# The last two tiles' rows reach the first expert block by one-hot products instead of a gather

## What was changed

With `LATE = 2`, the one-hot products of row numbers end with the tenth tile, and GpSimd asks for the first block's gather when ten tiles are in DRAM; slots of later tokens point at a row of zeros, `x_all[N]`. The gathered rows are transposed by a product with the identity that adds into PSUM, and the rows of tiles 10 and 11 are added there by products with a 128 x 220 one-hot matrix in f32 (`late_rows`). Two stores of zeros are new: the one row, and 512 KB over the last two tiles' rows in `x_all`, asked for at the third tile. The constants are loaded in three parts instead of two, and `keep_y(0)` no longer waits for the last of them. Slab 2 is asked for beside tile 10, slab 3 right after the last rows. `y_sorted` is cleared in other pieces and partly inside the attention loop. The first block stands ahead of the loop on all compute engines: the block counts are read, and on VectorE the records worked out, after it; the plan is worked out after the first block's split. The products that only keep TensorE busy (`spin`) are fewer.

```diff
@@ SyncE
             def send_rows(t):
                 sp.wait_ge(rows_copied, t + 1)
+                if t == NT - LATE:
+                    sp.wait_ge(zero_row_sent, 32)
                 sp.dma_start(x_all[t * P:(t + 1) * P, :], x_rows[:, t % 4, :]).then_inc(row_sent[t % 4], 16)
...
-            sp.dma_start(k_rows[0], tiles_in[0:P, 2 * BANK:3 * BANK]).then_inc(first_k_landed, 16)
             load_kq(1)
-            sp.dma_start(cst[:, first:], consts[:, first:]).then_inc(const_landed, 16)
+            sp.dma_start(k_rows[0], tiles_in[0:P, 2 * BANK:3 * BANK]).then_inc(first_k_landed, 16)
+            sp.dma_start(cst[:, first:second], consts[:, first:second]).then_inc(odec_landed, 16)
+            sp.dma_start(cst[:, second:], consts[:, second:]).then_inc(const_landed, 16)
...
+            sp.dma_start(x_all[N:N + 1, :].rearrange("o (a b) -> (o a) b", a=8), zero_i[0:8, 0:DM // 8].bitcast(F32)
+                         ).then_inc(zero_row_sent, 16)
             for t in range(NT):
...
                 if t:
                     send_rows(t - 1)
+                if t == NT - 2:
+                    load_slab(2)
...
+                if t == 2:
+                    sp.wait_ge(y_cleared, 1)
+                    sp.dma_start(x_all[N - LATE * P:N, :].rearrange("(p a) d -> p (a d)", p=P),
+                                 y_sorted[:, 14 * BANK:16 * BANK]).then_inc(zero_row_sent, 16)
             send_rows(NT - 1)
-            sp.wait_ge(row_sent[(NT - 1) % 4], 16 * NT // 4)
-            for j in (2, 3):
-                sp.dma_start(stage[:, j, :], slabs[j * P:(j + 1) * P, :]).then_inc(slab_landed[j], 16)
+            load_slab(3)
@@ GpSimd
-            scatter(NT - 2)
-            for i in range(4):
-                pool.wait_ge(row_sent[i], 16 * NT // 4)
-            pool.wait_ge(row_first_ready, 1)
-            gather()
-            scatter(NT - 1)
+            pool.wait_ge(zero_row_sent, 32)
+            for i in range(4):
+                pool.wait_ge(row_sent[i], 16 * len(range(i, NT - LATE, 4)))
+            pool.wait_ge(row_first_ready, 1)
+            gather()
+            scatter(NT - 2)
+            scatter(NT - 1)
+            for i in range(4):
+                pool.wait_ge(row_sent[i], 16 * NT // 4)
@@ ScalarE
+            clear(14, 16)
...
+                if t >= NT - 2:
+                    act.wait_ge(v_scaled, NT - 2)
+                    clear(2 * (t - NT + 2), 2 * (t - NT + 2) + 2)
             copy_rows(NT - 1)
-
+            clear(4, 8)
+            for b in range(2):
+                act.wait_ge(xt_ready, b + 1)
+                nc.scalar.activation(x_hi[:, 2 * b:2 * b + 2, 0:BLOCK], ps_late[:, b], ACT.Copy).then_inc(xt_hi_done, 1)
...
-            for lo in range(0, 16, 4):
-                clear(lo, lo + 4)
+            clear(8, 14)
...
-            split_x(1)
+            moe_block(0, False)
             act.wait_ge(shifted, 1)
             nc.scalar.activation(prob_all[:, :, :], prob_all[:, :, :], ACT.Exp).then_inc(exps_ready, 1)
             act.wait_ge(plan_ready, 1)
...
-            with act.Fori(0, last_i) as i:
+            with act.Fori(1, last_i) as i:
@@ VectorE
             def hot_slots(t):
+                if t >= NT - LATE:
+                    nc.vector.tensor_scalar(hot_late[:, t - NT + LATE, :], const("iota_s")[:, 0:BLOCK],
+                                            slot_all[:, t:t + 1], None, ALU.is_equal).then_inc(late_ready, 1)
+                    return
...
             for t in range(NT):
                 mask(t)
+                if t:
+                    choose(t - 1)
+                if t == NT - 1:
+                    dve.wait_ge(first_ready, 1)
+                    then(nc.vector.reduce_sum(first_sum[:, :], ps_first, AX.X))
+                    nc.vector.tensor_scalar(row_block[:, :], first_sum[:, :], float(N), None, ALU.add
+                                            ).then_inc(row_first_ready, 1)
+                if t >= 8:
+                    split_first(t - 8)
+                if t == 0:
+                    dve.wait_ge(odec_landed, 16)
+                keep_y(t)
                 if t == 0:
                     dve.wait_ge(const_landed, 48)
...
+            for n in (4, 5):
+                split_first(n)
             choose(NT - 1)
             rank_tile(NT - 1)
             hot_slots(NT - 1)
...
+            for n in (6, 7):
+                split_first(n)
+            for b in range(2):
+                dve.wait_ge(xt_hi_done, b + 1)
+                nc.vector.tensor_tensor(x_lo[:, 2 * b:2 * b + 2, 0:BLOCK], ps_late[:, b],
+                                        x_hi[:, 2 * b:2 * b + 2, 0:BLOCK].bitcast(F32), ALU.subtract).then_inc(xt_split, 1)
...
-            for n in range(4, 8):
-                split_first(n)
...
+            moe_block(0, False)
+            records_of_tokens()
+            with dve.Fori(1, last_i) as i:
@@ TensorE
                 scores(t)
-                if t >= 2:
+                if t == NT - 1:
+                    first_rows(t - 2).then_inc(first_ready, 1)
+                elif t >= 2:
                     first_rows(t - 2)
...
+            def late_rows(t):
+                j = t - NT + LATE
+                if j == 0:
+                    pe.wait_ge(masked, 2 * NT)
+                pe.wait_ge(rows_copied, t + 1)
+                pe.wait_ge(late_ready, j + 1)
+                for k in range(KT):
+                    done = nc.tensor.matmul(ps_late[:, k // 2, k % 2, :], x_rows[:, t % 4, k * P:(k + 1) * P],
+                                            hot_late[:, j, :], start=j == 0 and k % 2 == 0,
+                                            stop=j == LATE - 1 and k % 2 == 1, skip_group_check=True)
+                    if j == LATE - 1 and k % 2 == 1:
+                        done.then_inc(xt_ready, 1)
+
+            def gathered_rows():
+                for r, m in enumerate(HALVES):
+                    pe.wait_ge(slots_landed[r], 16)
+                    for k in range(KT):
+                        nc.tensor.matmul(ps_late[:, k // 2, k % 2, r * P:r * P + m], slot_rows[0:m, r, k * P:(k + 1) * P],
+                                         ident[0:m, 0:m], start=False, stop=False, skip_group_check=True)
+
             spin(3)
             route(NT - 1)
-            first_rows(NT - 2)
+            late_rows(NT - 2)
             logits(NT - 1)
             spin(5)
             rank_rows(NT - 1)
-            spin(2)
-            first_rows(NT - 1).then_inc(first_ready, 1)
+            gathered_rows()
             pe.wait_ge(picked_summed, NT)
             nc.tensor.matmul(ps_count, ones[:, :], picked[:, :], start=True, stop=True).then_inc(count_ready, 1)
+            late_rows(NT - 1)
+            spin(3)
...
-            spin(24)
-            transpose_slots(1)
-            spin(2)
+            moe_block(0, False)
             pe.wait_ge(plan_ready, 1)
...
-            with pe.Fori(0, last_i) as i:
+            with pe.Fori(1, last_i) as i:
```

More of the change, by code:

```diff
@@ L35 @@
 BLOCK = 220
+LATE = 2
 SLAB = 2048
@@ L80, in constants @@
     put("pair", np.stack([np.broadcast_to(t[:, None], (P, B * C)),
-                          np.broadcast_to(P * np.arange(B * C), (P, B * C))], axis=2))
+                          np.broadcast_to(P * np.arange(B * C) - B * S, (P, B * C))], axis=2))
     put("select", (t % COLS)[:, None] == np.arange(H)[None, :])
@@ L104, in build @@
     place, width = constant_layout(B, H, S, D)
-    x_all = nc.dram_tensor("x_all", [N, DM], F32).ap()
+    x_all = nc.dram_tensor("x_all", [N + 1, DM], F32).ap()
     slot_token = nc.dram_tensor("slot_token", [SLOTS, 1], I32).ap()
@@ L132, in build @@
         ps_down = [ps[:, 4:6, :], ps[:, 2:4, :]]
+        ps_late = ps[:, 0:2, 0:2 * BLOCK].rearrange("p b (k n) -> p b k n", k=2)
         ps_xt = ps[:, 6:8, :].rearrange("p r (k n) -> p r k n", k=KT)
@@ L145, in build @@
         ident = const("ident")
-        first = place["causal"][1]
+        first, second = place["causal"][1], place["odec"][1]
         wg = sb("wg", [P, KT, COLS], F32)
@@ L203, in build @@
         hot = sb("hot", [P, 2, 2, P], BF16)
+        hot_late = sb("hot_late", [P, LATE, BLOCK], F32)
         first_sum = sb("first_sum", [P, 2], F32)
@@ L235, in build @@
         causal_landed = sem("causal_landed")
+        odec_landed = sem("odec_landed")
         const_landed = sem("const_landed")
@@ L281, in build @@
         hot_ready = sem("hot_ready")
+        late_ready = sem("late_ready")
+        zero_row_sent = sem("zero_row_sent")
         first_ready = sem("first_ready")
@@ L351, in send_rows, with load_slab @@
                 sp.wait_ge(rows_copied, t + 1)
+                if t == NT - LATE:
+                    sp.wait_ge(zero_row_sent, 32)
                 sp.dma_start(x_all[t * P:(t + 1) * P, :], x_rows[:, t % 4, :]).then_inc(row_sent[t % 4], 16)
+            def load_slab(j):
+                sp.dma_start(stage[:, j, :], slabs[j * P:(j + 1) * P, :]).then_inc(slab_landed[j], 16)
             load_kq(0)
@@ L356, in _ @@
```

(88 more changed lines are left out.)

## What the kernel has to compute

```python
def _attn_ref(q, k, v):                       # (2, 8, 768, 64)
    for t in range(S):
        state = gamma * state + einsum('bhd,bhe->bhde', k[:, :, t], v[:, :, t])
        y[:, :, t] = scale * einsum('bhd,bhde->bhe', q[:, :, t], state)

def _moe_ref(x, w_gate, w1, w2, capacity):    # x (1536, 512), E = 8, F = 1024, capacity 384
    logits = x @ w_gate
    expert_idx = argmax(logits, axis=1)
    gate_w = softmax(logits)[arange(N), expert_idx]
    ...                                       # token i is the pos[i]-th of its expert, kept if pos[i] < capacity
    h = maximum(einsum('ecd,edf->ecf', disp, w1), 0.0)
    y = einsum('ecf,efd->ecd', h, w2)
    out[i] = gate_w[i] * y[expert_idx[i], pos[i]]     # for kept tokens

def _moe2_ref(x, w_in, w_out):                # (1536, 512) -> 2048 -> 512
    h = maximum(x @ w_in, 0.0)
    return h * h @ w_out
```

## Baseline

| | |
|---|---|
| time, median of three runs | 524.54 us |
| time of the profiled execution | 523.89 us |
| its span | 522.1 us |
| TensorE matmul busy | 499.2 us (96%) |
| VectorE busy | 281.1 us (54%) |
| ScalarE busy | 267.1 us (51%) |
| GpSimd busy | 134.7 us (26%) |
| moved by DMA | 82.36 MB, mean 158 GB/s |

### One profiled run, no edit

How to read it: one execution, slowest core, us unless ns; L and a number is a source line. 1 busy time by engine, 2 the same in 40 slices (tenths; PEclk the granted TensorE clock), 3 DMA queues, 4 the chain that set the end, 5 groups by cost and what they waited for, 6 DMA issues and landing times.

```text
span 522.1 us, 8938 instructions
## 1 busy us (share of the span) xinstructions
PE 499.2 (96%) x3149; PEld 436.3 (84%) x3149; DVE 281.1 (54%) x519; ACT 267.1 (51%) x426; POOL 134.7 (26%) x123
## 2 busy tenths in 40 slices
PE   6999976999999999999999999999999999999993
PEld 5888855999999999999788888888888888888882
DVE  3677873887788688778562333444333236332111
ACT  3546662857757767677553444354443337433210
POOL 1433520010010110680142221352212235122212
PEclk9999997999999999999999999999999999999998
DMA  8999535576575674785652222225223223100002
GB/s 279 288 302 343 147 128 192 213 283 231 200 281 182 260 278 160 224 241 167 221 215 97 91 82 80 106 74 222 80 80 136 87 99 111 50 0 0 0 0 80
DMA packets 20709, 82.36 MB, mean 158 GB/s; under 512 B 6609, under 2 KB 6865, under 8 KB 13521
## 3 DMA queue, kind: packets, MB, share of 16 engines
q1 hardware_dynamic: 17392, 72.63, 40.5%
q0 software_dynamic: 3008, 7.36, 3.7%
q10 hardware_dynamic: 288, 2.10, 1.1%
HBM read 75.72 MB, written 6.36 MB: 157 GB/s over the span
## 4 chain that ended last, share of the span: by engine, by line
PE 87%; DMA 4%; issue 3%; DVE 2%; ACT 1%; POOL 1%; SPq 1%; DVEq 0%; POOLq 0%; ACTq 0%
PE ps L315 49%; PE ps L335 18%; PE ps L337 9%; PE ps L1002 2%; PE ps L993 2%; PE ps L1101 2%; PE ps L985 1%; DMA slot_rows<-x_all,row_block 1%; DMA cap_i<-capacity 1%; PE ps L1029 1%; DMA x_all<-x_rows 1%; PE ps L1012 1%; PE ps L1023 1%; ACT w_hi L539 1%; POOL out L496 1%
## 5 line engine op out<-in xcount | busy, mean ns | idle before, releaser
L315 PE MATMUL ps<-w_hi,h_split 128*128 128x512 f32 x384 | 125.1, 389 | 0.0
L707 DVE TENSOR_TENSOR w_lo<-stage,w_hi 128x2048 fp32r<-128x2048 f32 x46 | 104.6, 2289 | 33.2 <-ACT w_hi L539 33.2
L315 PE MATMUL ps<-x_split,w_hi 128*128 128x512 f32 x384 | 118.3, 389 | 0.7 <-DVE x_split L928 0.7
L491 POOL TENSOR_TENSOR square<-relu 128x512 f32<-128x512 f32 x48 | 64.1, 1336 | 190.4 <-ACT relu L674 190.0
L539 ACT ACTIVATE w_hi<-stage 128x2048 fp32r<-128x2048 f32 x54 | 102.2, 1907 | 11.8 <-PE ps L315 11.8
L942 DVE TENSOR_TENSOR h_split<-square,h_split 128x512 fp32r<-128x512 f32 x48 | 33.2, 693 | 134.7 <-POOL square L491 134.7
L674 ACT ACTIVATE relu<-ps 128x512 f32<-128x512 f32 x48 | 28.6, 597 | 130.3 <-PE ps L315 130.3
L315 PEld LDWEIGHTS ps<-x_split,w_hi 128*128 128x128 f32 x384 | 72.0, 188 | 15.8 <-DVE x_split L928 1.0
L315 PEld LDWEIGHTS ps<-w_hi,h_split 128*128 128x128 f32 x384 | 72.0, 188 | 14.9
L335 PE MATMUL ps<-h_split,w_hi 128*128 128x440 f32 x256 | 80.3, 373 | 0.5 <-DVE w_lo L707 0.5
L335 PE MATMUL ps<-x_split,w_hi 128*128 128x440 f32 x256 | 79.9, 373 | 0.5 <-DVE x_split L834 0.4
(11 more groups left out here) (130 smaller groups left out, 520.2 us busy)
## 6 DMA issues: line engine op xcount, KB each, us to landing
stage<-slabs SPq DMA_DIRECT2D x54, 1024.0 KB, 4.9
y_sorted<-tiles_in SPq DMA_DIRECT2D x21, 512.0 KB, 8.8
x_all<-x_rows SPq DMA_DIRECT2D x12, 256.0 KB, 7.5
stage<-slabs ACTq DMA_DIRECT2D x2, 1024.0 KB, 11.5
y_sorted<-tiles_in SPq DMA_DIRECT2D x4, 256.0 KB, 6.0
cst<-consts SPq DMA_DIRECT2D x1, 549.0 KB, 6.5
slot_rows<-x_all,row_block POOLq DMA_INDIRECT x16, 5.2
row_next<-slot_token SPq DMA_DIRECT2D x14, 0.5 KB, 2.5
```

Source lines behind the costliest of these rows:

```text
L315: done = nc.tensor.matmul(out_ap, w[a], x[b], start=first and n == 0, stop=last and n == 2)
L491: nc.gpsimd.tensor_tensor(square[:, f % 2, :], relu[:, f % 2, :], relu[:, f % 2, :], ALU.mult).then_inc(f_square, 1)
L707: nc.vector.tensor_tensor(w_lo[:, j, :], stage[:, j, :], w_hi[:, j, :].bitcast(F32), ALU.subtract).then_inc(split_done, 1)
```

## Measured

Slower: a run takes 0.96% more time than it did.

| | before | after |
|---|---|---|
| time, median of four runs each | 524.63 us (524.53 to 526.23) | 530.78 us (527.79 to 532.79) |
| ratio | | 1.0096, 95% interval 1.0058 to 1.0134 |
| span of the profiled execution | 522.1 us | 526.0 us |
| moved by DMA | 82.36 MB | 82.91 MB |

The change made the kernel slower, by about 5 us by the ratio (the medians lie 6.2 us apart). Executions of one kernel differ by 4.7 to 6.5 us on one chip here (the kernel before took 522.88 to 531.05 us over the three chips of the experiments), so the timed ratios carry the verdicts and one trace shows only where time can go.

What follows compares the result with a forecast made beforehand. One chain from 66 to 85.4 us, the last tile's rows through store and gather to the first block, sets the pace. -8.3 + 1.2 + 1.0 + 0.6 = -5.5 us and a little clock gain: 518.8 us, between 516.0 and 522.3.

Steps and rivals of the forecast that it cites:

- The first block can start 8.3 us earlier: Gather after ten tiles: issued near 66.0 instead of 74.89 us, first block starts at 76.8 to 77.3 us, 8.3 us less.
- terms behind the gather: Between gather and first block: 0.7 us adding its second half, 1.7 us for the last tile, 1.2 us copy and split.
- The plan moves behind the split at no more cost: Plan, about 4.4 us, moves beside the first block's first products, costing no more than the block's late start had before.
- The records cost 1.0 us, the block counts 0.6 us: Between first two blocks: records make VectorE's first sum about 1 us late; reading counts on TensorE costs about 0.6 us.
- The zeros cost 1.6 us, less 0.4 us for the start: 512 KB zero store ahead of a full DMA stretch costs 1.6 us; earlier small constants return some 0.4 us.
- The prediction's sentence on the other side: Zeros and early slab delay tenth tile's store and gather some 5 us; plan, records stall TensorE 2 us each: 525.8 us.
- a little back from less idle time: TensorE's clock has less idle time to fall in; a little back, its size not given separately, within about 518.8 us.

Runs made afterwards that it cites:

- the new start alone: Kernel before with only the new order of first loads, constants in three pieces, VectorE's first scaled tile ahead of the last: 527.82 us, ratio 0.9999.
- the change with the plan early, no 512 KB of zeros and the old start: Kernel after with the plan worked out during the first gather, no 512 KB zeros, first loads in their old order: 527.76 us, ratio 1.0022.

## Looking back

### Why the prediction was wrong

It said 518.8 us, faster with 0.93; measured was 530.78 us, slower by 1.0%. The main cause is that the plan (which expert and which slots each block has) was moved behind the first block's split, so the second block's rows are asked for too late. With the plan worked out while the first gather is under way the kernel takes 523.79 us, a ratio to the kernel before of 0.9985 instead of 1.0096. In a pair on one chip, both without the 512 KB of zeros, the plan's place makes 530.21 against 524.32 us, 5.9 us. That edit also puts two quarters of the low part of slab 1 behind the split, which was not tried by itself. In the trace of the kernel after they held nothing up: VectorE's last split starts at 80.94 us, right behind ScalarE's copy, which ends at 80.92 us.

A second cost comes with the new buffers: the extra row, the new tile and a 2 KB store together make the kernel before 0.72% slower (interval 0.44% to 1.00%), 3.8 us. That they cost the same in the changed kernel is assumed below, not shown.

**"The first block can start 8.3 us earlier": right from the last tile's scores on.** From there to the end of the first split it is 16.2 us instead of 24.0 us, 7.8 us less in the two traces. By the clock of the traces the block starts only 3.8 us earlier (81.55 against 85.37 us), since the attention ends 3.9 us later. The gather's first half landed 6.67 us after its first issue, where 7.0 us were set down for both; adding the halves took 2.22 us, where 0.7 us were set down for the second; the last tile's products took 1.61 us, where 1.7 us were. The prediction's terms behind the gather add up to 3.6 us, so to 76.6 us and not to its 76.8 to 77.3 us; measured were 5.1 us behind the first half's landing.

**"The plan moves behind the split at no more cost": the step that failed.** The prediction asked only what the plan does to the first block's first products, and there the cost is small: TensorE waited 1.2 us for VectorE's first sums. It did not ask who else waits for the plan. SyncE's queue does: it stood 12.7 us until the plan was there at 85.83 us (75.10 us before), then read its counts and rows and asked for the second block's row numbers at 89.00 us. Before, that queue waited 0.3 us for the plan and then 7.8 us for the scatters that fill the table of row numbers, and asked at 86.06 us. So a first block that starts 3.8 us earlier got a second block whose rows are asked for 2.9 us later. Its gather, issued from 92.96 us on, landed at 102.7 us. TensorE was through with the products ahead of the transposes 16.6 us after the first split, stood 4.0 us for the gather and transposed 0.6 us between its halves: 21.2 us to the last of the transposes, instead of 16.2 us.

The gather was also slow: its second half took 8.27 us from issue, beside slabs at 404 GB/s. The Trainium skill's page "DMA: Bandwidth & Descriptors", section "Issuing engines are not separate DMA queues", says that transfers started by different engines run on the same 16 DMA engines and interleave. The trace agrees: GpSimd's gather and SyncE's slabs share a stretch with a DMA share of 1.01.

A timely plan does not save the whole lead either. With the plan early, the last tile's scatter landed at 84.09 us, and the second block's row numbers were asked for at 87.19 us, 3.3 us behind the start of the first block, against 0.7 us before. The prediction had no term for this wait.

**"The records cost 1.0 us, the block counts 0.6 us": not too small, though the second block seems to say so.** From the second block's transposes to the third's it is 23.2 us instead of 20.6 us in the two traces, 2.6 us. VectorE's first sum of the second block comes at 115.28 us, behind the records' end at 114.51 us, and TensorE waits 0.8 us for it. But the clock has a part in it: behind the 4 us wait for the gather TensorE's granted clock was 0.58 for 4.1 us. In the two kernels with the plan early, with and without the 512 KB of zeros, records and counts stand at the same place, the wait for the gather was 1.1 us or none, the clock stayed at 1.00, and the distance is 21.6 and 21.8 us. So records and counts cost 1.0 to 1.2 us, and the other 1.4 to 1.6 us follow from the late plan. The records were not tried by themselves.

**"The zeros cost 1.6 us, less 0.4 us for the start": neither shown nor excluded.** Zeros alone make a ratio of 1.0015 (0.9987 to 1.0043), the new start alone 0.9999 (0.9973 to 1.0025). The first trace after seemed to say that the zeros cost 4 us, since the attention was that much longer. Without them the kernel still took 530.21 us.

**What the prediction did not have at all** is the cost that comes with the buffers. It would account for the small gain of the kernel with the plan early, only 0.15% (interval 0.33% faster to 0.04% slower), although its trace is 4.8 us shorter behind the last tile's scores (522.1 less 66.20, against 522.1 less 61.39): most of that goes back in the attention. The eight traces of kernels with the new buffers start the last tile's scores between 65.3 and 67.9 us; the three without at 61.4, 63.3 and 68.2 us, so traces alone would not have shown it. On one chip the buffers and the small store alone made a ratio of 1.0072, and with them the change with the plan early, no 512 KB of zeros and the old start made 1.0022.

The sum, then, behind the attention: 7.8 us won, 5.0 us lost in the first block, 2.6 us in the second, nothing left; ahead of it the 3.8 us that come with the buffers and perhaps a little for the zeros. That makes 3.6 to 4.4 us slower, where the ratio gives 5.0 us (3.0 to 7.0 us). It is an estimate: it adds differences of single traces to ratios of timed runs. The prediction's sentence on the other side named stalls by plan and records and came to 525.8 us, but put them on VectorE and gave them too little chance.

**The clock.** The prediction expected a little back from less idle time. At the first block that came: before, the clock was 0.50 from 82.3 to 85.4 us and 0.88 up to 91.4 us; after, TensorE idled 1.9 us ahead of the gathered rows and kept a granted clock of 1.00. At the second block it went back again, by the wait for the gather. In the kernel with the plan early and no zeros TensorE did little between 74.6 and 78.9 us, then ran at 0.51, the 1.2 GHz level, until 85.2 us, and the last tile's products took 2.99 instead of 1.61 us. The Trainium skill's page "TensorE: Matmul & The Clock Gate", section "What's actually happening", says that the array is throttled unless activity releases it, with two levels only, 1.2 and 2.4 GHz; the durations agree, close to one and two times the same.

### What to carry to other kernels

When a computation is moved later because its nearest reader has time, list all its readers, and follow each to the next stage's first wait: here a DMA queue two steps away from the engine at work was the one that could not wait. A lead won at the head of a pipelined loop counts only if the second turn's inputs come earlier by as much. When a stage behind a wait takes longer, read its granted clock before charging the time to the stage's own work: here 1.4 to 1.6 of 2.6 us were the clock's. In a stage where the DMA engines are full, time a kernel that only takes up the new buffers before blaming the new work.

### What the runs showed that was not expected

One more row of a DRAM tensor, one SBUF tile that nothing uses and a store of 2 KB made the kernel 0.72% slower (0.44% to 1.00%). Whether it is the place in DRAM, the place in SBUF or the small store, and by what mechanism, stays open.

The same kernel, the one before, had medians of 524.94, 527.43 and 526.88 us on three chips and ranges of 4.7 to 6.5 us on each: 522.88 to 527.56, 524.57 to 531.05 and 523.97 to 530.16 us. The four runs of it beside the first result ranged over only 1.7 us, so they told little of this.
